# Re-timed first units, weight rows, casts and last stores in a one-core attention, gating and MLP kernel

### Which function is being tuned?

```python
scores = scale * q @ k^T + bias(slope of head, distance)
scores = where(is_global | is_local, scores, -1e9)      # n_global=8, n_local=96
a = exp(scores - max); a = a / (sum(a) + 1e-9)
x = (a @ v) as [B, S, 512]

h = relu(x @ w_in); u, v = halves of h                   # w_in 512 x 1024
v_n = layer_norm(v)
gated = u * (w_spatial @ v_n + b_spatial)                # w_spatial 768 x 768
x = gated @ w_out                                        # 512 x 512

u = x + (x^T @ U @ V)^T                                  # U 768 x 32, V 32 x 768
out = u + relu(u @ w_ch1) @ w_ch2                        # 512 x 2048, 2048 x 512
```

### What does the change do?

- The flag is computed by GpSimd after it has asked for the first weight chunk, no longer by VectorE, and TensorE's second set of idle products ahead of the branch is gone. The small bias patches are made by VectorE after the first two `biased`.
- Of tile 2, keys are loaded and turned before queries; ScalarE casts its queries at k=4 (it was k=3), and `x_hi(0)` is done before the copy of unit 4's probabilities, not behind it.
- In units 0 to 7 VectorE scales both heads' probabilities (ScalarE scaled one). `FOUR` is 7: the score banks alternate for units 0 to 6 (0 to 7 before). The first projection piece of batch 0 goes with unit 5 (unit 6 before), and the others stay where they were.
- The rows of `w_spatial` are asked for earlier (the first set after chunk 4, the second before the last two deviations), turned at k=18 (22), and their high and low parts are made at k=19 and 23 (25 and 27). In the mixing, ScalarE makes the high parts of the next tile one step earlier.
- In the last block the MLP's last two steps run for tiles 0 to 2 first and then for tile 3; the last tile is added and stored in two halves, the second half from ScalarE's queue.

```diff
+SHARED = 8
-FOUR = 8
+FOUR = 7
...
+                for a in (1, 0) if tile == 2 else (0, 1):           # sync: load q, k of a tile
...
+                part = slice(0, DM // 2 if m == B * NT - 1 else DM)
+                sp.dma_start(out_d[m, :, part], ys[m % TB][:, part]).then_inc(s[f"stored{m % TB}"], 16)
...
             load_chunk(0)                                            # gpsimd
+            pool.wait_ge(s["n_loaded"], 32)
+            for a in range(2):
+                pool.tensor_copy(flag_n[:, a:a + 1], n_raw[:, 2 * a:2 * a + 1]).then_inc(s["flag_step"], 1)
+            pool.wait_ge(s["flag_step"], 2)
+            pool.tensor_scalar(fl[:, 0:1], flag_n[:, 0:1], float(G), None, ALU.is_gt).then_inc(s["flag_step"], 1)
+            pool.tensor_scalar(fl[:, 1:2], flag_n[:, 1:2], float(P - G + 1), None, ALU.is_gt).then_inc(s["flag_step"], 1)
+            pool.tensor_scalar(fl[:, 2:3], flag_n[:, 1:2], 1.0, None, ALU.is_lt).then_inc(s["flag_step"], 1)
+            pool.wait_ge(s["flag_step"], 5)
+            pool.tensor_tensor(fl[:, 0:1], fl[:, 0:1], fl[:, 1:2], ALU.add).then_inc(s["flag_step"], 1)
+            pool.wait_ge(s["flag_step"], 6)
+            pool.tensor_tensor(fl[:, 0:1], fl[:, 0:1], fl[:, 2:3], ALU.add).then_inc(s["flag_step"], 1)
+            pool.wait_ge(s["flag_step"], 7)
+            pool.tensor_scalar(dense_flag[:, :], fl[:, 0:1], 0.0, None, ALU.is_gt).then_inc(s["dense_ready"], 1)
...
+                if n == ready["in"]:
+                    load_rows(0, 0)
             split_u((0, 1))
-            load_rows(0, 0)
             deviation(3)
             split_u((3,))
             split_u_low()
+            load_rows(0, 1)
             for m in (4, 5):
...
-            for t in range(1, NT):
+            for t in range(2, NT):
                 load_rows(0, t)
...
             def normal_half(k):                                      # scalar
+                if k < SHARED:
+                    return
...
-                if k >= NP and k % NP == 0:
+                if k > NP and k % NP == 0:
                     x_hi(k // NP - 1)
...
-                    if k in (25, 27):
-                        wsp_hi(0, 0, (k - 25) // 2, False)
-                    if k == 3:
+                    if k in (19, 23):
+                        wsp_hi(0, 0, (k - 19) // NP, False)
+                    if k == 4:
                         set_first(2, 0, q_turned[:, 0, :, :])
+                    if k == NP:
+                        x_hi(0)
                     probs_out(k)
...
                     probs_out(a + 1)
+                    if t + 1 < NT:
+                        for h in range(2):
+                            wsp_hi(0, t + 1, h, False)
                     exps(a + 4)
                     if a + 3 <= LAST:
                         normal_half(a + 3)
-                    if t + 1 < NT:
-                        for h in range(2):
-                            wsp_hi(0, t + 1, h, False)
...
-            dve.tensor_scalar(fl[:, 0:1], ng, float(G), None, ALU.is_gt)
-            dve.tensor_scalar(fl[:, 1:2], nl, float(P - G + 1), None, ALU.is_gt)
-            dve.tensor_scalar(fl[:, 2:3], nl, 1.0, None, ALU.is_lt)
...
-            step(dve.tensor_tensor(fl[:, 0:1], fl[:, 0:1], fl[:, 1:2], ALU.max))
-            step(dve.tensor_tensor(fl[:, 0:1], fl[:, 0:1], fl[:, 2:3], ALU.max))
-            dve.tensor_copy(dense_flag[:, :], fl[:, 0:1]).then_inc(s["dense_ready"], 1)
...
                 w = width(k // NP % NT)                              # vector: normalise(k)
+                if k < SHARED:
+                    dve.tensor_scalar(pr[:, k % 3, 1, 0:w], pr[:, k % 3, 1, 0:w],
+                                      inverse[:, k % 3, 1:2], None, ALU.mult)
...
                 biased(0)
                 biased(1)
+                set_patches()
                 normalise(0)
                 for k in range(ALONE):
...
-                    unit(k, False)
+                    unit(k, k == NP + 1)
...
-                    if k == 22:
+                    if k == 18:
                         turn_wsp(0, 0)
-                    if k in (25, 27):
-                        wsp_lo(0, 0, (k - 25) // 2, False)
+                    if k in (19, 23):
+                        wsp_lo(0, 0, (k - 19) // NP, False)
...
+                parts = 2 if m == B * NT - 1 else 1                  # vector: y_out(m)
+                for a in range(parts):
+                    part = slice(a * DM // parts, (a + 1) * DM // parts)
+                    dve.tensor_tensor(ys[j][:, part], y_ps(j)[:, part], tokens[:, m, part],
+                                      ALU.add).then_inc(s["y_ready"], 1)
...
-            pe.wait_ge(s["first_set"], 2)                            # tensor
-            keep_busy(0, WARM)
             pe.wait_ge(s["dense_ready"], 1)
             dense = pe.value_load(dense_flag[0:1, 0:1], min_val=0, max_val=1)
+            pe.wait_ge(s["first_set"], 2)
...
-                pe.wait_ge(s["normal_half"], k + 1)
+                if k >= SHARED:
+                    pe.wait_ge(s["normal_half"], k + 1 - SHARED)
...
-                    unit(k, k - LAG if k >= LAG else None)
+                    unit(k, 0 if k == LAG - 1 else k - LAG if k > LAG else None)
                     if k in (2, 3):
-                        turn_first(2, k - 2)
+                        turn_first(2, 3 - k)
...
+                for tiles in (range(TB - 1), range(TB - 1, TB)):
+                    for n in (NB * NF - 2, NB * NF - 1):
+                        down(n, tiles)
```

More of the change, by code:

```diff
@@ L327, in program @@
         ng, nl, gl, fl = small[:, 12:13], small[:, 13:14], small[:, 14:15], small[:, 15:18]
+        flag_n = small[:, 4:6]
         gl_win = small[:, 18:19]
@@ L341, in program @@
             d_values d_xT_hi d_xT_lo d_eps_added d_inverse_ready d_step d_biased d_exp d_normal d_transposed d_pT d_av
-            piece_hi chunk_hi chunk_split u_split v4_hi v4_split
+            flag_step piece_hi chunk_hi chunk_split u_split v4_hi v4_split
             xT_hi xT_lo uv v_done u_relu v_relu stats_ready meanvar_ready var_ready rstd_ready normed
@@ L448, in _ @@
                     wait(sp, "qk_turned", tile if tile >= NT else tile - 1)
-                for a in range(2):
+                for a in (1, 0) if tile == 2 else (0, 1):
                     (load_first if tile < FIRST else load_qk)(sp, tile, a)
@@ L468, in _ @@
                 wait(sp, "y_ready", m + 1)
-                sp.dma_start(out_d[m, :, :], ys[m % TB][:, :]).then_inc(s[f"stored{m % TB}"], 16)
+                part = slice(0, DM // 2 if m == B * NT - 1 else DM)
+                sp.dma_start(out_d[m, :, part], ys[m % TB][:, part]).then_inc(s[f"stored{m % TB}"], 16)
             for j in range(TB):
-                sp.wait_ge(s[f"stored{j}"], 16 * NB)
+                sp.wait_ge(s[f"stored{j}"], 16 * (NB + (j == TB - 1)))
         @block.gpsimd
@@ L611, in set_first @@
             def set_first(tile, a, dst):
-                act.wait_ge(s["first_turned"], 2 * tile + a + 1)
+                act.wait_ge(s["first_turned"], 6 if tile == 2 else 2 * tile + a + 1)
                 act.activation(dst, turned_first(tile, a),
@@ L882, in finish @@
                             uT_hi((n + 1) // NF, j)
+                wait(act, "y_ready", B * NT + 1)
+                act.dma_start(out_d[B * NT - 1, :, DM // 2:DM],
+                              ys[TB - 1][:, DM // 2:DM]).then_inc(s[f"stored{TB - 1}"], 16)
             with act.If(dense == 0):
@@ L924, in _ @@
             dve.tensor_tensor(loc, near, far, ALU.add)
-            dve.tensor_scalar(glo, beyond, gl_win, None, ALU.add)
-            step(dve.tensor_tensor(fl[:, 0:1], fl[:, 0:1], fl[:, 1:2], ALU.max))
-            step(dve.tensor_tensor(fl[:, 0:1], fl[:, 0:1], fl[:, 2:3], ALU.max))
-            dve.tensor_copy(dense_flag[:, :], fl[:, 0:1]).then_inc(s["dense_ready"], 1)
+            step(dve.tensor_scalar(glo, beyond, gl_win, None, ALU.add))
             def local_bias(dst, tmp, r, step):
@@ L958, in set_first_keys @@
             def set_first_keys(tile):
-                dve.wait_ge(s["first_turned"], 2 * tile + 2)
+                dve.wait_ge(s["first_turned"], tile + 3)
                 dve.tensor_copy(k_turned[:, :, tile, 0:P], turned_first(tile, 1))
@@ L962, in set_first_keys, with set_patches @@
                 dve.tensor_copy(k_turned[:, :, tile - 1, P:SLOT], k_turned[:, :, 0, 0:G]).then_inc(s["qk_turned"], 1)
-            dve.tensor_copy(patch[:, 2, 0, :], loc[:, P:P + G])
-            step(dve.tensor_tensor(patch[:, 1, 0, :], loc[:, P - G:P], glo, ALU.max))
+            step(dve.tensor_copy(patch[:, 2, 0, :], loc[:, P:P + G]))
             step(dve.tensor_tensor(loc[:, P:P + G], loc[:, P:P + G], glo, ALU.max))
             dve.tensor_scalar(bias[:, 1, :], loc, 0.5, None, ALU.mult).then_inc(s["bias_set"], 1)
-            step(dve.tensor_copy(patch[:, 0, 0, :], loc[:, P:P + G]))
```

(45 more changed lines are left out.)

### Where does the old version spend its time?

The page is one execution under the profiler, slowest core; times in us unless marked ns, Lnnn a source line. Parts: engine busy times, 40 slices in busy tenths (PEclk is TensorE's granted clock), DMA queues, the critical chain, the costliest instruction groups (busy, mean ns, idle before and its releaser), DMA issues.

```text
span 538.1 us, 7594 instructions
## 1 busy us (share of the span) xinstructions
PE 521.8 (97%) x2664; PEld 410.6 (76%) x2664; DVE 279.3 (52%) x769; ACT 188.7 (35%) x469; POOL 132.6 (25%) x164
## 2 busy tenths in 40 slices
PE   7799999889999999999999999999999999999996
PEld 6566666567776778888888888888888888888885
DVE  4768888876777438776424456341246523111112
ACT  3777787756657434233320010121010120101010
POOL 5843321242222001283399940000000000000000
PEclk9989999989999999999999999999999999999999
DMA  7777575656453214185033310020000002000002
GB/s 164 182 174 147 115 146 115 124 105 134 77 96 52 87 30 72 26 150 106 0 118 117 118 40 2 0 79 0 1 0 0 1 0 80 0 1 0 1 0 83
DMA packets 72010, 36.89 MB, mean 69 GB/s; under 512 B 57376, under 2 KB 66592, under 8 KB 71968
## 3 DMA queue, kind: packets, MB, share of 16 engines
q1 hardware_dynamic: 50704, 20.10, 18.2%
q0 software_dynamic: 4512, 14.29, 9.4%
q10 hardware_dynamic: 16752, 1.97, 2.7%
HBM read 32.15 MB, written 3.15 MB: 66 GB/s over the span
## 4 chain that ended last, share of the span: by engine, by line
PE 74%; DVE 3%; issue 1%; DMA 1%; ACT 1%; POOL 1%; DVEq 0%; ACTq 0%
PE ps L1407 68%; PE ps L1376 2%; PE ps L1452 1%; PE ps L1541 1%; PE ps L1424 1%; DMA wsp<-in_moe_w_spatial 1%; DVE wsp_turned L1118 1%; PE ps L1551 1%; DVE sc L1004 0%; POOL wsp L532 0%; DVE q_turned L951 0%; DVE xT_lo L977 0%; DVE gT_lo L1139 0%; DVE k_turned L951 0%; DVE pr L1019 0%
## 5 line engine op out<-in xcount | busy, mean ns | idle before, releaser
L1324 DVE SCALAR_TENSOR_TENSOR hT_lo<-ps,hT_hi 128x512 fp32r<-128x512 f32 x48 | 33.2, 692 | 167.5 <-ACT hT_hi L870 167.5
L870 ACT ACTIVATE hT_hi<-ps 128x512 fp32r<-128x512 f32 x48 | 28.7, 598 | 223.2 <-PE ps L1407 223.2
L668 ACT ACTIVATE pr<-sc,small 128x256 f32<-128x256 f32 (+1 forms) x96 | 46.3, 483 | 38.3 <-DVE small L1004 37.9
L1004 DVE CUSTOM_DVE_ANT_0 sc<-ps,bias 128x256 f32<-128x256 f32 (+1 forms) x96 | 35.0, 399 | 13.5 <-PE ps L1424 11.2
L1407 PE MATMUL ps<-win_hi,xT_hi 128*128 128x512 f32 x96 | 40.1, 418 | 0.0
L1173 DVE STREAM_TRANSPOSE ys<-tokens 32x128 f32<-32x128 f32 x128 | 38.7, 302 | 1.8
L1407 PE MATMUL ps<-win_hi,xT_lo 128*128 128x512 f32 x96 | 37.7, 393 | 0.0
L1407 PE MATMUL ps<-win_lo,xT_hi 128*128 128x512 f32 x96 | 37.5, 391 | 0.0
L1407 PE MATMUL ps<-uT_hi,w1a_hi 128*128 128x512 f32 x96 | 37.5, 390 | 0.0
L1407 PE MATMUL ps<-uT_hi,w1a_lo 128*128 128x512 f32 x96 | 37.4, 389 | 0.0
L1407 PE MATMUL ps<-w2a_hi,hT_hi 128*128 128x512 f32 x96 | 37.3, 389 | 0.0
(11 more groups left out here) (162 smaller groups left out, 1109.5 us busy)
## 6 DMA issues: line engine op xcount, KB each, us to landing
w_raw<-in_moe_w_ch POOLq DMA_DIRECT2D x16, 512.0 KB, 4.1
vn<-in_v SPq DMA_DIRECT2D x12, 256.0 KB, 3.3
out<-ys SPq DMA_DIRECT2D x12, 256.0 KB, 3.1
qk_late<-in_q SPq DMA_DIRECT2D x24, 112.0 KB, 3.8
qk_late<-in_k SPq DMA_DIRECT2D x24, 112.0 KB, 3.9
wsp<-in_moe_w_spatial POOLq DMA_DIRECT2D x28, 96.0 KB, 4.0
vp<-in_v SPq DMA_DIRECT2D x10, 224.0 KB, 4.3
w_raw<-in_moe_w_in POOLq DMA_DIRECT2D x4, 512.0 KB, 5.0
```

What stands on the lines that cost most here:

```text
L668: act.activation(pr[:, k % 3, e, 0:w], sc[:, k % 2, e, 0:w], ACT.Exp, bias=nmax[:, k % 2, e:e + 1], scale=-1.0, accum_out=sums[:, k % 3, e ...
L870: act.activation(hT[0][:, n % 2, :], h1_ps(n), ACT.Relu).then_inc(s["hT_hi"], 1)
L1004: dve.tensor_tensor_reduce(out=sc[:, k % 2, e, 0:w], in0=scores_ps(k, e)[:, 0:w], in1=bias[:, 2 * p + e, WINDOW - w:WINDOW], scale=-SCALE, ...
L1324: dve.scalar_tensor_tensor(hT[1][:, n % 2, :], h1_ps(n), 0.0, hT[0][:, n % 2, :], ALU.max, ALU.subtract).then_inc(s["hT_lo"], 1)
```

### How long did it take before?

| | before |
|---|---|
| time, median of 3 runs (lowest, highest) | 538.58 us (537.92, 540.86) |
| profiled execution: its time, its span | 539.94 us, 538.1 us |
| TensorE (PE) busy | 521.8 us, 97% |
| VectorE (DVE) busy | 279.3 us, 52% |
| ScalarE (ACT) busy | 188.7 us, 35% |
| GpSimd (POOL) busy | 132.6 us, 25% |
| granted TensorE clock, mean | 0.992 |

### Faster or slower?

About level: a run takes 0.43% less time than it did.

| | before | changed |
|---|---|---|
| time, median (lowest, highest), 13 runs each | 539.39 us (537.92, 541.27) | 537.12 us (535.28, 538.10) |
| ratio to before, 95% interval | | 0.9957 [0.9943, 0.9971] |
| span of the profiled execution | 538.1 us | 534.7 us |

The account below looks back on a forecast made before the run. TensorE was taken to bound the kernel (521.8 of 538.1 us busy). Gains of 1.0 + 2.5 + 1.2 + 2.5 + 0.3 = 7.5 us gave 531.1, set to 531.5 us for the second scaling's possible cost; range 527.5 to 536.0.

Parts of the forecast that it names:

- the opening: Before the first scores: without ten idle products, the scores follow GpSimd's flag, put near 8.5 us; about 1.0 us gained.
- tile 2: Turn of tile 2's queries and keys: keys first and later casts take out 1.5 us of waiting and 1.0 of clock.
- the hand-over: At 112 to 114 us: requesting rows earlier removes VectorE's 1.99 us wait and TensorE's 1.73; 2.5 us with the clock.
- the end: Last addition and store: two half additions and half stores in place of whole ones, an estimated 0.3 us gained.
- the second scaling: Both heads scaled on VectorE: frees ScalarE 0.4 to 0.5 us per unit, costs VectorE 0.3 to 0.7; counted 0.
- strongest way to slower: VectorE's eight more scalings cost 4 us, the clock drop about 1.5, and waits near 26 and 114 only move; 541.5 us.
- The middle: TensorE lacks 1.7 us between 95 and 108 us; spreading out the weight rows' turns and casts gives back 1.2.
- the clock's return: Granted clock, 0.50 after tile 2's wait and 0.77 after the hand-over's, recovers: 1.0 us at tile 2, part of 2.5 later.

### Why was the prediction wrong?

The forecast was 531.5 us, from five gains: 1.0 in the opening without idle products, 2.5 at tile 2 with the clock, 1.2 where the weight rows are turned and cast, 2.5 at the hand-over to the mixing, 0.3 at the end; the second scaling on VectorE was counted as 0, with 0.4 us on top of the sum for what it might cost. The kernel took 537.12 us, outside the range of 527.5 to 536.0. Below, a unit begins when TensorE starts to transpose its probabilities.

**The main cause: the second scaling is not free, it costs 3.1 us.** With all of the change but this one part (ScalarE scales the second head again) the kernel took 533.71 us, ratio to before 0.9900 against the changed kernel's 0.9957, and unit 8 began at 34.6 us and not at 37.1. Nothing else differs between the two, and the granted clock is 1.00 in both from 8 to 122 us.

The prediction had set ScalarE's 0.4 to 0.5 us a unit against VectorE's 0.3 to 0.7 and called them even. ScalarE's figure was right (eight scalings, 3.55 us). On VectorE the second head's eight added 5.36 us (sixteen take 8.73, and the eight of the kernel with one head there 3.37), 0.67 each and so the top of its range. Nor was the rest of its reading right: it took VectorE for nearly full from 15 to 28 us, from a row of 4.61 of 5 us that holds from 15 to 20 only; from 20 to 25 VectorE was busy 2.86 us. It is the rest of the change that fills it there. From 15 to 25 us VectorE was busy 7.47 of 10 us before, 8.81 with all of the change but the second scaling, and 9.53 with it; ScalarE 7.77, 7.95 and 4.56. So the added time reaches TensorE, the engine that counts: from 20 to 25 us it has 2.75 us of work with the second scaling and 4.07 without. The price belongs to the combination: the second scaling added alone to the kernel before put unit 8 back by 0.6 us only (36.9 to 37.5), and the ratio of the times, 1.0014 [0.9997, 1.0031], does not tell it from nothing. The prediction had named this danger in its strongest way to slower, at 4 us, and left it out of its sum.

**Why a scaling is dear just there: VectorE waits for GpSimd.** The timeline of the changed kernel, VectorE and GpSimd together:

```profile
15.22 0.29 DVE L1043 TENSOR_SCALAR pr<-pr,small 128x128 f32<-128x128 f32 x1
...
15.39 0.72 POOL L508 TENSOR_TENSOR win_lo<-w_raw,win_hi 128x256 fp32r<-128x256 f32 x1
15.42 0.78 DVE L1045 TENSOR_SCALAR pr<-pr,small 128x128 f32<-128x128 f32 x1
...
20.91 0.29 DVE L1043 TENSOR_SCALAR pr<-pr,small 128x128 f32<-128x128 f32 x1
21.08 0.73 POOL L508 TENSOR_TENSOR win_lo<-w_raw,win_hi 128x256 fp32r<-128x256 f32 x1
21.11 0.77 DVE L1045 TENSOR_SCALAR pr<-pr,small 128x128 f32<-128x128 f32 x1
...
23.32 0.87 DVE L1045 TENSOR_SCALAR pr<-pr,small 128x256 f32<-128x256 f32 x1
23.32 0.72 POOL L508 TENSOR_TENSOR win_lo<-w_raw,win_hi 128x256 fp32r<-128x256 f32 x1
```

A scaling of 128x128 takes 0.29 us when it starts ahead of a subtraction of GpSimd and 0.77 or 0.78 when it starts behind one; one of 128x256 that starts with a subtraction takes 0.87. The three long ones end at 16.20, 21.88 and 24.19 us, and the subtractions at 16.11, 21.81 and 24.04. And the same instructions in the changed kernel with the first four weight chunks loaded straight into the high tile and the low tile zero, so that GpSimd splits nothing there:

```profile
16.70 0.29 DVE L1056 TENSOR_SCALAR pr<-pr,small 128x128 f32<-128x128 f32 x1
16.90 0.28 DVE L1058 TENSOR_SCALAR pr<-pr,small 128x128 f32<-128x128 f32 x1
...
25.78 0.35 DVE L1056 TENSOR_SCALAR pr<-pr,small 128x256 f32<-128x256 f32 x1
26.05 0.35 DVE L1058 TENSOR_SCALAR pr<-pr,small 128x256 f32<-128x256 f32 x1
```

The sixteen scalings of units 0 to 7 take 8.73 us with GpSimd splitting and 5.20 without; the eight that VectorE does when ScalarE has the second head take 3.37. With GpSimd quiet the second scaling on VectorE even gained 1.0 us at unit 8 (33.9 to 32.9), where it lost 2.5 with GpSimd at work (34.6 to 37.1); the times of the two quiet kernels, 534.16 and 533.29 us, can't be told apart. So the loss comes from the place and not from the idea: GpSimd is busy 4.4 to 4.5 us of every 5 from 15 to 25 us. The Trainium skill, on the page SBUF — State Buffer, section Who interferes with whom, says that VectorE and GpSimd share a pair of ports which the instruction issued first holds to its end, while the other "fully blocks". It counts `tensor_scalar` and copies among VectorE's operations that can take the pair, in a two-port mode, and says that an operation with two inputs in SBUF contends with a GpSimd instruction that reads SBUF. The trace agrees: the ends above are 0.07 to 0.15 us behind GpSimd's. The two-input addition on 128x2 elements takes 0.15 us with GpSimd quiet and up to 0.52 here, while the reciprocal takes 0.17 every time.

**The tile-2 wait did not go; it moved.** Keys before queries and the later casts were to take out 1.5 us of waiting. TensorE now waits 2.06 us for VectorE to copy tile 2's keys out of the PSUM bank that the queries are turned into next, where it had waited 1.63 us for scaled probabilities. VectorE comes to that copy only at 24.11 us, behind the dear scalings of unit 4. In the kernel with ScalarE scaling again, the copy starts at 21.52 us, TensorE waits 0.93 us for it, and unit 8 is 2.3 us ahead of before. Of these, 0.9 is the opening's and 1.4 is left for tile 2, where 2.5 had been forecast. Up to 1.0 of the 1.4 is clock that some executions of the kernel before do not lose either: with one line moved far behind this place, so that the program up to here is the same, it had the clock at 1.00 and unit 8 at 35.9 us. So the reordering by itself is worth 0.4 us against that execution, and the forecast's term for tile 2 was too large even without the second scaling.

**The opening was right.** GpSimd's flag is ready at 8.39 us, the first scores start at 9.54 and not at 10.76, and unit 0 is 0.9 us ahead (1.0 was forecast). The lack of the idle products cost little: the first scores take 1.23 us in both kernels, and the two groups of products ahead of unit 0 take 0.80 and 0.83 us, where they took 0.57 and 0.71; these 0.35 us are what unit 0 lacks of the 1.22 by which the scores start sooner. By unit 3 the gain has been spent.

**The middle gained nothing (1.2 forecast).** TensorE's wait at unit 27 is 1.16 us against 1.27, though the weight rows and their casts have left that stretch. The timeline of the changed kernel shows what is still there:

```profile
92.74 0.68 DVE L1000 TENSOR_TENSOR xT_lo<-ps,xT_hi 128x512 fp32r<-128x512 f32 x1
93.34 0.68 DVE L1102 BATCH_NORM_STATS2 small<-vf 128x6 f32<-128x512 f32 x1
...
94.49 0.35 DVE L1007 COPY bias<-patch 128x128 f32<-128x128 f32 x2
95.05 0.43 DVE L1027 CUSTOM_DVE_ANT_0 sc<-ps,bias 128x256 f32<-128x256 f32 x1 [0.21 <-DVE bias L1007]
...
97.86 0.41 PE L1411 MATMUL ps<-ident,pr 128*128 128x128 f32 x2 [1.16 <-ACT pT L702]
```

The low part of x, the statistics and the bias patch stand ahead of the unit's bias on VectorE and keep the units behind it late. The prediction took what was near the wait for its cause; no run moved these three, so that they are the cause is read from the order of the lines, not tested. ScalarE may have a part in it too: its copy of probabilities, for which TensorE waits, starts at 97.35 us, behind a copy of 0.58 us for the gating.

**The hand-over was right (2.5 forecast).** Units 30 to 32 took 10.35 us before and 7.44 after. Of these 2.9 us 0.9 may be clock, as the last section says, so that the rows are worth 2.0 to 2.9. One line of the change, the second request for rows ahead of the last two deviations, does it alone: with it the kernel before took 536.54 us, ratio 0.9950 [0.9931, 0.9968], and these units 7.4 us. Another 0.7 us came later: units 32 to 47 took 66.5 us before and 65.8 in the changed kernel, but 66.6 with only that line, and the wait of 0.76 us for the low part of the turned rows near 164 us is gone only in the changed kernel. The earlier high parts on ScalarE are the part of the change that bears on it; they were not tried alone.

**The end gained under 0.1 us (0.3 forecast).** From the start of the last tile's addition to the end of the span it was 4.57 us before (533.53 to 538.1) and 4.49 after (530.21 to 534.7). Splitting the addition and the store in two makes each shorter, but two additions one behind the other and a second issue come in:

```profile
530.21 0.76 DVE L1371 TENSOR_TENSOR ys<-ps,tokens 128x256 f32<-128x256 f32 x2 [0.67 <-PE ps L1439]
530.66 0.33 SPq L472 DMA_DIRECT2D out<-ys  x1
531.00 0.37 ACTq L906 DMA_DIRECT2D out<-ys  x1
```

Put together by milestones, before to changed: -0.9 at unit 0, +1.2 on the way to unit 30, -2.9 at the hand-over, -0.7 up to unit 47, -0.1 at the end, which is the 3.4 us between the two spans. Without the second scaling the same sum is -6.2 us, and the ratio of the times, 0.9900, is worth 5.4: inside the forecast's range, and short of its 7.5 by the middle and a part of tile 2.

### What carries over to other kernels?

Before an instruction is moved between two engines, look at the busy share of both in that stretch, not over the whole run, and as the rest of the change will leave it. Here about the same added work on VectorE, 5.3 us, put the next milestone back by 0.6 us where VectorE had been busy 75% of the time, and by 2.5 us where it had been busy 88%. While GpSimd works on SBUF, price a scaling or a copy on VectorE by the longest of its like in that stretch, as the gaps depend on which starts first; with GpSimd quiet the same move may pay. A wait that names one producer can move to the next one when the engine behind both is full, so one part of a bundle can eat what the others bring. Time the bundle without that part: the part alone, in the old kernel, showed next to nothing here.

### What did the runs show of the hardware beside that?

The granted clock fell in one execution and not in another behind the same idle time. A window of the kernel before (busy TensorE, its weight loads, VectorE, ScalarE, GpSimd; granted clock, DMA share, GB/s):

```profile
25.00:28.00 3.00, 1.37 (x10) 0.83 (x12) 2.86 (x15) 2.41 (x8) 2.54 (x6) 0.95 0.72 170
```

and in that kernel with one line moved at a much later place, so that the program up to here is the same:

```profile
25.00:28.00 3.00, 1.37 (x14) 0.83 (x16) 2.86 (x15) 2.43 (x8) 2.54 (x6) 1.00 0.52 128
28.00:31.00 3.00, 2.50 (x21) 1.78 (x18) 2.75 (x9) 2.40 (x9) 2.83 (x6) 1.00 1.01 221
```

TensorE is busy 1.37 us of 3 in both. From 28 to 31 us the granted clock is then 0.50 (1.2 GHz) in the kernel before and 1.00 (2.4 GHz) in the other, and unit 8 comes at 36.9 and at 35.9 us. Near 118 us it is alike: 0.77 before, and 1.00 in the kernel with only the second scaling added, in which VectorE waits as long for its rows (2.13 us, and 1.99 before); units 30 to 32 take 10.4 and 9.4 us. So the profiled execution of before carries an estimated 1.9 us of slow clock that others need not, from these two differences (36.89 less 35.89 and 10.35 less 9.43), 0.9 us of the hand-over's 2.9 among it. This goes with the 3.4 us between the profiled spans, where the medians are 2.3 us apart. The Trainium skill, on the page TensorE: Matmul & The Clock Gate, section What's actually happening, says that the gate looks at activity on a beat of its own, so that the same kernel can meet it at another phase; two like stretches with different clocks fit that. The prediction had booked the clock's return as certain, 1.0 us at tile 2 and a share of the 2.5.
